# Early values, held queries and a turned route product in a one-core attention and mixture kernel

## The chip, the core and the metric

The kernel runs on one core of one Trainium2 chip. The metric is the device time of one execution in microseconds (us). Engines are called by their profile names: PE (matrix products; PEld is its weight load), DVE (vector), ACT (scalar), POOL (general), and SP, which here only issues transfers. The kernel before takes 1147.56 us (median of 3 runs, 1145.31 to 1148.12).

## The reference, cut to what matters

Everything is float32. Three stages follow each other:

```python
# 1. delta-rule attention: 4 batches x 8 heads, 768 positions, head width 48
k_n = k / (norm(k) + 1e-6)
for t in range(768):
    y[t] = q[t] @ state
    state += beta[t] * outer(k_n[t], v[t] - k_n[t] @ state)
# 2. dense layer on 3072 tokens: 384 -> 2048 -> 384
h = x @ w_in;  g = maximum(0.01 * h, h);  z = g @ w_out
# 3. mixture of 8 experts (384 -> 1024 -> 384), the best one for each token
logits = z @ w_gate;  eom = 1 / (1 + exp(-(z @ w_output_gate)))
out[token] = softmax(logits)[best] * eom[best] * (relu(z @ w1[best]) @ w2[best])
```

The 16 route columns (8 of `w_gate`, 8 of `w_output_gate`) are multiplied into the second dense weight: `w_out @ w_route` is 2048 x 16, and is kept as 16 more columns of `w_out`, so that one product gives both z and the route logits. That small product, `w_out @ w_route`, is the route product below.

## The kernel before, in words

The 768 positions are cut into 6 groups of 128. In each group the recurrence is solved in closed form. A group has these steps: `diag_scores` (128 small 32x32 products of keys with themselves, into PSUM), `norms` (DVE: a transpose, then nine small steps, among them the lengths of the keys), `invert` (a triangular inverse of 32x32 blocks, 2 opening operations and 31 pairs of them, L290 and L294), `inverse` (DVE, L656: turns the result for PE), `scores` of keys and of queries (L882), `ks` (what the state already answers, subtracted from the values by DVE at L664), seven `solve` stages (L939 and L948, with copies at L524 and L678 and subtractions at L676 between them), `outputs` (L964, L959) and `new_state` (L973). The dense layer of a group, 96 pieces (L990 for `w_in`, L1010 for `w_out`), is spread among the attention steps of the next group by the list `ORDER`. The experts run last, tile by tile.

Group 0 has no dense work beside it. DVE does its inverse; POOL does the inverse of all later groups. PE does, in this order: 14 warm-up products (L1026), diag_scores(0), the product that sorts beta (L1030), the key scores and query scores of group 0, the route product (L1049: 48 products, each with a 128x128 piece of `w_out` as the weight and 16 columns moving), the seven solve stages of group 0, outputs(0), diag_scores(1), and then the list of group 0.

SP issues transfers in program order: keys of group 0, beta, queries of group 0 (L330), the route weights, `w_out` transposed (L351, in six parts, each pair waiting for the pair before), values of group 0 (L334, L337), then keys of group 1, `w_in` and more. The values of group 1 (`v_sb[1]`) are issued after the first attention outputs have been moved (L305) and `w_out` has been issued (L376).

Before POOL inverts group 1 it multiplies the values of group 1 by the key lengths (`scale_v`, L450). Three semaphores matter: `v_scaled` counts groups whose values are scaled, `diag_mm` groups whose small products have ended, `inv_step` steps of the inverse. The product of `solve` stage 0 of group g waits for the turned inverse (`tdt_ready`) and for the subtracted values (`r_ready`).

Of the kernel before, what the change touches and what calls it, by code (L numbers as in the profile page):

```python
# [14 lines left out]
P = 128  # L15
# [6 lines left out]
BS = 32  # L22
# [8 lines left out]
DM = H * D  # L31
KD = DM // P
F1 = 2048
NF1 = F1 // P
# [3 lines left out]
NL = 2 * NE  # L38
# [5 lines left out]
NW = 4  # L44
WARM_UP = 14
STAGES = 2 * NB - 1
# [98 lines left out]
def build(nc, kt, qt, k_rows, v_rows, k_blocks, beta_blocks, w_in, w_out, w_out_t, w_route, w1, w2, out):  # L145
    with ExitStack() as ctx:
        def sb(name, shape, dt=F32):
            return ctx.enter_context(nc.sbuf_tensor(name, shape, dt))

        def sem(name):  # L150
            return ctx.enter_context(nc.semaphore(name))
# [15 lines left out]
        v_sb = [views[n].rearrange("p (a r d) -> p a r d", a=2, r=R) for n in ("v0", "v1")]  # L167
# [22 lines left out]
        late = sb("late", [P, sum(late_sizes.values())])  # L190
# [9 lines left out]
        wout = sb("wout", [P, NF1, DM + NL])  # L200
        wroute = sb("wroute", [P, KD, NL])

        mask2 = sb("mask2", [P, 2, P])
        upper = sb("upper", [P, P])
        ones = sb("ones", [P, P])
# [38 lines left out]

        consts = sem("consts"); zeroed = sem("zeroed"); masks_ready = sem("masks_ready"); wroute_mm = sem("wroute_mm"); weights_ready = sem("weights_ready")
        kt_loaded = sem("kt_loaded"); qt_loaded = sem("qt_loaded"); k_loaded = sem("k_loaded"); beta_loaded = sem("beta_loaded")
        state_clear = sem("state_clear"); kt_ordered = sem("kt_ordered"); diag_mm = sem("diag_mm")
# [24 lines left out]
        def clear_x(eng, g):  # L272

            if g >= 1:
                eng.wait_ge(tdt_ready, g)
            eng.memset(x_flat, 0.0).then_inc(inv_step, 1)
# [41 lines left out]
        def _(sp):  # L318
# [9 lines left out]
            def load_qt(c):  # L328
                for a in range(2):
                    sp.dma_start(qts[a * HI:a * HI + D, :, :].rearrange("d (b r) t -> d b (r t)", b=B),  # L330
                                 qt[:, c, a].rearrange("b d r c t -> d b (r c t)")).then_inc(qt_loaded, 16)
# [24 lines left out]
            for b in range(B):  # L356
                sp.dma_start(beta_in[b * NP:(b + 1) * NP, :, :], beta_blocks[b].rearrange("c x i -> x c i")).then_inc(beta_loaded, 16)
            load_qt(0)
            sp.dma_start(wroute[:, :, :], w_route.rearrange("(k p) n -> p k n", p=P)).then_inc(route_loaded, 16)
            load_halves(woutT, w_out_t, woutT_loaded)  # L360
            load_rows(v_sb[0], v_rows, 0, v_loaded[0])
            sp.wait_ge(state_clear, 1)
            for dst in (kts, qts):
# [8 lines left out]
            for i in range(4):  # L372
# [3 lines left out]
                sp.dma_start(wout[:, f, 0:DM], w_out.rearrange("(f p) n -> p f n", p=P)[:, f, :]).then_inc(wout_loaded[i % 2], 16)  # L376
            load_rows(v_sb[1], v_rows, 1, v_loaded[1])
            wait(state_mm, 1)
# [43 lines left out]
        def _(pool):  # L422
# [44 lines left out]
            for a in range(2):  # L467
                mqa = mq[:, a * R:(a + 1) * R, :]
                pool.tensor_tensor(mqa, mqa, mask2[:, a:a + 1, :].broadcast_to([P, R, P]), ALU.mult).then_inc(q_masked, 2)
            clear_x(pool, 1)  # L470
            scale_v(1)
            invert(pool, 1)
            for g in range(NG):
# [33 lines left out]
        def _(act):  # L507
# [65 lines left out]
            ins.then_inc(v_scaled, 1)  # L573
            act.wait_ge(wroute_mm, 1)
            act.copy(wout[:, :, DM:DM + NL], hp[:, 1, 0:NF1 * NL].rearrange("p (f n) -> p f n", f=NF1)).then_inc(weights_ready, 1)
            for s in range(STAGES):
                solve(0, s)
            copy_y(0, 0)
            move_y(act, 0, 0, XT_PARTS[FIRST_MOVES:])
# [42 lines left out]
        def _(dve):  # L622
            def norms(g):

                dve.wait_ge(diag_mm, g + 1)
                if g >= 1:
                    dve.wait_ge(inv_step, INV * g)
                banks = x2p if g < 2 else hp
                dve.transpose(g_sb, banks[:, :, :].rearrange("p a (r j) -> p j a r", r=R)).then_inc(diag_ready, 1)  # L629
# [118 lines left out]
            def assign(i):  # L748
# [18 lines left out]
                assert n[0] == GATE + ASSIGN[i], n[0]  # L767

            dve.memset(views["state"], 0.0).then_inc(state_clear, 1)
            clear_x(dve, 0)  # L770
# [43 lines left out]
            n = [0]  # L814
# [40 lines left out]
        def _(pe):  # L855
# [159 lines left out]
            def ranks(i):  # L1015
# [6 lines left out]
                pe.matmul(bank[:, (B + lo) * NE:(B + hi) * NE], ones[:, :], ohv, start=True, stop=True).then_inc(rank_mm, 1)  # L1022

            pe.wait_ge(consts, 12)
            for n in range(WARM_UP):
                pe.matmul(hp[:, 1, 0:P], ones[:, :], ident[:, :], start=True, stop=True)  # L1026
            diag_scores(0)
# [10 lines left out]
            for s in range(4):  # L1038
# [4 lines left out]
                scores(score_banks(s), s, qts).then_inc(q_mm, 1)  # L1043
            pe.wait_ge(route_loaded, 16)
            for i in range(2):
                pe.wait_ge(woutT_loaded[i], 16 * KD)
            for f in range(NF1):
                for k in range(KD):
                    ins = pe.matmul(hp[:, 1, f * NL:(f + 1) * NL], woutT[:, k, f * P:(f + 1) * P], wroute[:, k, :],  # L1049
                                    start=(k == 0), stop=(k == KD - 1))  # L1050
            ins.then_inc(wroute_mm, 1)
            for s in range(STAGES):
                solve(0, s)
            outputs(0)
            diag_scores(1)
# [91 lines left out]
```

## Time and profile before

| | us |
|---|---|
| median of 3 runs | 1147.56 |
| the profiled execution | 1145.75 |
| its span | 1144.0 |
| PE busy | 1079.9 (94%) |
| DVE, POOL, ACT busy | 317.3, 281.5, 182.2 |

PE is busy for 94% of the span. In the forty slices of the page (28.6 us each) its busy share is lowest in three places: the first slice (6 tenths), the sixth (143 to 172 us, 5 tenths), and a late one where the experts begin (5 tenths). The granted PE clock of the page is below full speed in the first three slices (8, 5 and 6 tenths), in the sixth (7), and once late (8). Busy time does not tell what a change is worth; the chain of waits at those places does.

### The profile page before, as it was taken

Reading aid. Unit: us, or ns where it says so; the run is one execution under the profiler, and the core shown is the slowest. Engines: PE = TensorE matmul, PEld = TensorE weight load, DVE = VectorE, ACT = ScalarE, POOL = GpSimd, SP = SyncE. Lnnn points to the kernel's source line nnn. Section 1 sums busy time; section 2 is a strip of 40 time slices with the busy share of each in tenths; the row PEclk is TensorE's granted clock in tenths of the full one; section 3 lists DMA queues with packets and bytes.
Section 4 is the critical chain, followed back from the end, with each engine's and each line's share of the span. In section 5 each row is a group of like instructions: output and inputs, shape, how many; then the busy total and the mean of one; then the engine's idle time right before and its main releaser. Section 6 shows DMA issues by size and latency. Waiting matters only on the chain.

```text
span 1144.0 us, 23955 instructions
## 1 busy us (share of the span) xinstructions
PE 1079.9 (94%) x10353; PEld 846.0 (74%) x10353; DVE 317.3 (28%) x758; ACT 182.2 (16%) x357; POOL 281.5 (25%) x419
## 2 busy tenths in 40 slices
PE   6989958999999999999999999999599999999996
PEld 5878647767776877686786877767387887887884
DVE  4734033244140623153232511201311111111110
ACT  2312011211311212121211211101010101101100
POOL 0301830581183107610381100100411110110110
PEclk8569979999999999999999999999899999999998
DMA  8527010511220213020200019200244441011110
GB/s 204 165 50 201 7 29 3 112 26 32 53 61 0 57 29 86 1 53 6 57 1 1 30 27 369 96 7 0 84 149 145 147 143 34 30 39 34 34 35 16
DMA packets 65944, 75.90 MB, mean 66 GB/s; under 512 B 23119, under 2 KB 53553, under 8 KB 65824
## 3 DMA queue, kind: packets, MB, share of 16 engines
q1 hardware_dynamic: 58480, 50.77, 17.4%
q0 software_dynamic: 6912, 23.63, 5.7%
q8 instruction: 71, 1.16, 0.4%
q10 hardware_dynamic: 464, 0.20, 0.1%
q14 instruction: 17, 0.14, 0.0%
HBM read 58.55 MB, written 11.83 MB: 62 GB/s over the span
## 4 chain that ended last, share of the span: by engine, by line
PE 78%; POOL 8%; issue 8%; DVE 3%; DMA 2%; SPq 1%; ACT 0%; POOLq 0%; DVEq 0%
PE x2p L1010 19%; PE hp L990 18%; PE x2p L1100 13%; PE hp L1110 13%; PE att L948 3%; POOL arena L294 3%; POOL arena L290 3%; PE att L939 3%; PE att L882 2%; PE att L964 2%; PE att L959 2%; DVE arena L294 1%; DVE arena L290 1%; PE att L914 1%; PE hp L1084 1%
## 5 line engine op out<-in xcount | busy, mean ns | idle before, releaser
L1010 PE MATMUL x2p<-wout,late 128*128 128x400 f32 x768 | 269.9, 504 | 0.0
L1010 PEld LDWEIGHTS x2p<-wout,late 128*128 128x128 f32 x768 | 142.8, 190 | 102.1 <-issue 0.9
L1100 PEld LDWEIGHTS x2p<-arena 128*128 128x128 f32 x1344 | 156.9, 194 | 8.1 <-ACT arena L602 1.0
L1100 PE MATMUL x2p<-arena 128*128 128x128 f32 x1344 | 157.2, 278 | 0.6 <-ACT arena L602 0.6
L1110 PE MATMUL hp<-arena 128*128 128x384 f32 x448 | 149.1, 486 | 0.0
L990 PE MATMUL hp<-arena,win 128*128 128x256 f32 x576 | 134.6, 389 | 1.4 <-DVE arena L629 1.4
L990 PE MATMUL hp<-late,win 128*128 128x256 f32 x576 | 130.2, 384 | 0.0
L990 PEld LDWEIGHTS hp<-arena,win 128*128 128x128 f32 x576 | 109.4, 194 | 18.4 <-issue 1.5
L990 PEld LDWEIGHTS hp<-late,win 128*128 128x128 f32 x576 | 109.6, 192 | 16.6
L1110 PEld LDWEIGHTS hp<-arena 128*128 128x128 f32 x448 | 82.9, 190 | 51.9
L707 DVE SCALAR_TENSOR_TENSOR late<-late 128x512 f32<-128x512 f32 x96 | 71.7, 747 | 155.2 <-ACT late L541 154.9
L497 POOL DMA_INDIRECT out<-arena,token x28 | 27.9, 998 | 263.0 <-DVE arena L851 263.0
L541 ACT COPY late<-hp 128x512 f32<-128x512 f32 x96 | 56.2, 585 | 218.8 <-PE hp L990 218.8
L294 POOL TENSOR_TENSOR arena<-arena 128x31 f32<-128x31 f32 (+15 forms) x155 | 86.4, 557 | 12.1
L290 POOL TENSOR_TENSOR arena<-arena 128x31 f32<-128x31 f32 (+15 forms) x155 | 85.3, 551 | 12.2
L458 POOL DMA_INDIRECT slots<-late,slot_i x24 | 23.7, 989 | 252.0 <-DVE slot_i L766 246.1
L450 POOL TENSOR_TENSOR arena<-arena,nrm_rows 128x1536 f32<-128x1536 f32 x5 | 13.8, 2762 | 245.7 <-DVE dd L648 191.7
L851 DVE TENSOR_SCALAR arena<-hp,weight 128x384 f32<-128x384 f32 x28 | 17.3, 618 | 175.8 <-PE hp L1110 175.8
L712 DVE COPY lg<-x2p 128x16 f32<-128x16 f32 x24 | 4.2, 175 | 213.1 <-PE x2p L1010 213.1
L939 PE MATMUL att<-arena 32*32 32x48 f32 x1536 | 43.1, 215 | 18.2 <-DVE arena L664 15.0
L617 ACT ACTIVATE arena<-x2p 128x512 f32<-128x512 f32 x28 | 16.7, 597 | 271.6 <-PE x2p L1100 271.6
L939 PEld LDWEIGHTS att<-arena 32*32 32x32 f32 x1536 | 39.4, 115 | 27.6 <-issue 27.5
(135 smaller groups left out, 831.9 us busy)
## 6 DMA issues: line engine op xcount, KB each, us to landing
arena<-in_w SPq DMA_DIRECT2D x8, 1536.0 KB, 16.7
arena<-in_w POOLq DMA_DIRECT2D x8, 1536.0 KB, 9.1
arena<-slots SPq DMA_DIRECT2D x29, 193.0 KB, 2.3
arena<-in_qt SPq DMA_DIRECT2D x12, 384.0 KB, 6.6
late<-in_w_out_t SPq DMA_DIRECT2D x6, 512.0 KB, 6.2
win<-in_w_in SPq DMA_DIRECT2D x6, 512.0 KB, 4.4
wout<-in_w_out SPq DMA_DIRECT2D x4, 768.0 KB, 5.5
arena<-in_kt SPq DMA_DIRECT2D x7, 384.0 KB
```

The lines of the kernel that those rows point to most:

```text
L290: eng.tensor_tensor(pv, x_sb[:, 0:n_c, j:j + 1].broadcast_to([P, n_c, n_i]), g_sb[:, j:j + 1, j + 1:BS].broadcast_to([P, n_c, n_i]), ALU.m ...
L294: eng.tensor_tensor(xv, xv, pv, ALU.subtract).then_inc(inv_step, 1)
L458: pool.indirect_dma_start(slots[:, :], bass.IndirectOffsetOnAxis(slot_i[:, s:s + 1].bitcast(U32), 0), rows[:, s, :], None).then_inc(rows_s ...
L497: pool.indirect_dma_start(out, bass.IndirectOffsetOnAxis(token[:, 0:1].bitcast(U32), 0), y_sb, None, bounds_check=N - 1, oob_is_err=False) ...
L541: act.copy(ht[:, 2 * m:2 * m + 2, :].rearrange("p f t -> p (f t)"), hp[:, m % 2, :]).then_inc(h_copied, 1)
L707: dve.scalar_tensor_tensor(hv, hv, 0.01, hv, ALU.mult, ALU.max).then_inc(h_ready, 1)
L939: ins = pe.matmul(att[blk, 2 * half + a, (r - half * RH) * D:(r - half * RH + 1) * D], tdt[blk, a * R + r, :], v_sb[g % 2][blk, a, r, :], ...
L948: ins = pe.matmul(att[blk, 2 * half + a, (r - half * RH) * D:(r - half * RH + 1) * D], mk[rows_in[a], a * R + r, blk], w_sb[rows_in[a], a, ...
L990: ins = pe.matmul(hp[:, m % 2, j * PAIR_T:(j + 1) * PAIR_T], win[:, k, f * P:(f + 1) * P], xt[g % 2][:, k, pair * PAIR_T:(pair + 1) * PAIR ...
L1010: ins = pe.matmul(x2p[:, t, 0:DM + NL], ht[:, f, t * P:(t + 1) * P], wout[:, f, :], start=(f == 0), stop=(f == NF1 - 1))
L1100: ins = pe.matmul(x2p[:, m // 4, (m % 4) * P:(m % 4 + 1) * P], w1_sb[e % NW][:, k, m * P:(m + 1) * P], xt2[:, k, :], start=(k == 0), stop= ...
L1110: ins = pe.matmul(hp[:, 0, 0:DM], h2[:, m, :], w2_sb[e % NW][:, m, :], start=(m == 0), stop=(m == NF2 - 1))
```

## The change

It has five parts. (1) The values of group 1 are loaded right after `w_out` transposed, ahead of group 1's keys, and no longer after `w_out`. POOL inverts group 1 first and scales its values afterwards; `norms` of group g now also waits until the values of group g-1 are scaled. (2) SP waits until diag_scores(0) has ended before it issues the queries of group 0, and then the rest; the values of group 0 move ahead of `w_out` transposed. (3) The route product is turned round: the route weights, padded to 32 columns, are the weight, and 512 columns of `w_out` transposed move; four such products write four strips of 32 partitions of one PSUM bank. 12 products take the place of 48. ACT copies the bank, PE turns it back with four 128x128 transposes, and ACT copies the 16 wanted columns of each piece. (4) The route product stands after solve stage 0 of group 0, and the transposes after stage 2; before, it stood ahead of all stages. (5) The warm-up is 4 products of 384 columns; before, 14 of 128.

```diff
-WARM_UP = 14
+WARM_UP = 4
...
-        wroute = sb("wroute", [P, KD, NL])
+        wroute = sb("wroute", [P, KD, BS])
+        route_t = late[:, KD * F1:KD * F1 + 4 * P]
...  (SP)
+            wait(diag_mm, 1)
             load_qt(0)
-            sp.dma_start(wroute[:, :, :], w_route.rearrange("(k p) n -> p k n", p=P)).then_inc(route_loaded, 16)
+            wait(state_clear, 2)
+            sp.dma_start(wroute[:, :, 0:NL], w_route.rearrange("(k p) n -> p k n", p=P)).then_inc(route_loaded, 16)
+            load_rows(v_sb[0], v_rows, 0, v_loaded[0])
             load_halves(woutT, w_out_t, woutT_loaded)
-            load_rows(v_sb[0], v_rows, 0, v_loaded[0])
-            sp.wait_ge(state_clear, 1)
+            load_rows(v_sb[1], v_rows, 1, v_loaded[1])
...
-            load_rows(v_sb[1], v_rows, 1, v_loaded[1])
             wait(state_mm, 1)
...  (POOL)
+            invert(pool, 1)
             scale_v(1)
-            invert(pool, 1)
...  (ACT)
-            act.wait_ge(wroute_mm, 1)
-            act.copy(wout[:, :, DM:DM + NL], hp[:, 1, 0:NF1 * NL].rearrange("p (f n) -> p f n", f=NF1)).then_inc(weights_ready, 1)
             for s in range(STAGES):
                 solve(0, s)
+                if s == 0:
+                    act.wait_ge(wroute_mm, 1)
+                    act.copy(route_t, hp[:, 0, :]).then_inc(route_copied, 1)
+                if s == 2:
+                    act.wait_ge(route_turned, 1)
+                    act.copy(wout[:, :, DM:DM + NL].rearrange("p (c j) n -> p c j n", c=4),
+                             hp[:, 1, :].rearrange("p (j c n) -> p c j n", j=4, c=4)[:, :, :, 0:NL]).then_inc(weights_ready, 1)
...  (DVE, norms)
                 if g >= 1:
                     dve.wait_ge(inv_step, INV * g)
+                    dve.wait_ge(v_scaled, g)
...  (PE)
+                for k in range(KD):
+                    for c in range(4):
+                        ins = pe.matmul(hp[c * BS:(c + 1) * BS, 0, :], wroute[:, k, :], woutT[:, k, c * 4 * P:(c + 1) * 4 * P],
+                                        start=(k == 0), stop=(k == KD - 1))
...
-                pe.matmul(hp[:, 1, 0:P], ones[:, :], ident[:, :], start=True, stop=True)
+                pe.matmul(hp[:, 1, 0:DM], ones[:, :], padrows[:, 0:DM], start=True, stop=True)
...
             for s in range(STAGES):
                 solve(0, s)
+                if s == 0:
+                    route_products()
+                if s == 2:
+                    pe.wait_ge(route_copied, 1)
+                    for j in range(4):
+                        ins = pe.transpose(hp[:, 1, j * P:(j + 1) * P], route_t[:, j * P:(j + 1) * P], ident[:, :])
+                    ins.then_inc(route_turned, 1)
```

PE from its start to the outputs of group 0, before (`late` holds `w_out` transposed, `att` the attention's PSUM):

```order
L1026 MATMUL hp<-ident,ones 128x128 x14
L872 MATMUL x2p<-arena 32x32 x128
L1030 MATMUL hp<-beta_in,perm 128x192
L882 MATMUL att<-arena 128x128 x64
L1049 MATMUL hp<-wroute,late 128x16 x48
L939 MATMUL att<-arena 32x48 x32
L948 MATMUL att<-arena 32x48 x32
L939 MATMUL att<-arena 32x48 x32
L948 MATMUL att<-arena 32x48 x32
```

The same stretch of PE after:

```order
L1048 MATMUL hp<-padrows,ones 128x384 x4
L882 MATMUL x2p<-arena 32x32 x128
L1052 MATMUL hp<-beta_in,perm 128x192
L892 MATMUL att<-arena 128x128 x64
L949 MATMUL att<-arena 32x48 x32
L1042 MATMUL hp<-late,wroute 32x512 x12
L958 MATMUL att<-arena 32x48 x32
L949 MATMUL att<-arena 32x48 x32
L1073 MATMUL hp<-ident,late 128x128 x4
L958 MATMUL att<-arena 32x48 x32
```

The 48 narrow route products are gone from between the scores and the first solve stage; 12 wide ones follow stage 0, and 4 transposes follow stage 2.

SP from its start to the keys of group 1, before:

```order
L354 DMA arena<-in_kt 48x4x512 x2
L357 DMA beta_in<-in_beta_blocks 32x6x32 x4
L330 DMA arena<-in_qt 48x4x512 x2
L359 DMA wroute<-in_w_route 128x3x16
L351 DMA late<-in_w_out_t 128x1024 x6
L334 DMA arena<-in_v_rows 128x4x192
L337 DMA arena<-in_v_rows 32x4x192 x4
L364 DMA arena<-arena 16x2048 x2
L321 DMA arena<-in_kt 48x4x512
```

And after (a wait for diag_scores(0) stands between rows 2 and 3, which the list does not show):

```order
L356 DMA arena<-in_kt 48x4x512 x2
L359 DMA beta_in<-in_beta_blocks 32x6x32 x4
L332 DMA arena<-in_qt 48x4x512 x2
L363 DMA wroute<-in_w_route 128x3x16
L336 DMA arena<-in_v_rows 128x4x192
L339 DMA arena<-in_v_rows 32x4x192 x4
L353 DMA late<-in_w_out_t 128x1024 x6
L336 DMA arena<-in_v_rows 128x4x192
L339 DMA arena<-in_v_rows 32x4x192 x4
L368 DMA arena<-arena 16x2048 x2
L323 DMA arena<-in_kt 48x4x512
```

The values of group 0 moved ahead of `w_out` transposed, and the values of group 1 came in behind it.

## Rows read from the trace of the kernel before

**Rows 1.** Waits of PE, whole span: total us, times, longest us.
```profile
PE att L939 <- DVE arena L664: 15.0, 2, 12.3
PE x2p L872 <- issue: 8.8, 2, 7.6
PE hp L872 <- issue: 6.5, 3, 2.2
```

**Rows 2.** Chain of waits, 0 to 140 us: start, us, what.
```profile
103.10 8.14 DMA arena<-in_v_rows
111.39 2.76 POOL arena L450
```

**Rows 3.** Timeline, 86 to 171 us: start, us, engine line op, [idle before].
```profile
87.41 0.19 DVE L648 TENSOR_TENSOR dd<-tmp,beta 128x32 f32<-128x32 f32 x1
...
111.38 2.77 POOL L450 TENSOR_TENSOR arena<-arena,nrm_rows 128x1536 f32<-128x1536 f32 x1 [54.05 <-DMA arena<-in_v_rows]
114.11 0.70 POOL L283 TENSOR_TENSOR arena<-dd,ones 128x32 f32<-128x32 f32 x1
...
139.62 0.17 DVE L712 COPY lg<-x2p 128x16 f32<-128x16 f32 x1 [10.57 <-PE x2p L1010]
142.97 2.78 PE L990 MATMUL hp<-arena,win 128*128 128x256 f32 x12
...
154.99 2.00 DVE L656 STREAM_TRANSPOSE arena<-arena 128x1024 f32<-128x1024 f32 x1 [15.19 <-POOL arena L294]
158.01 2.77 PE L939 MATMUL att<-arena 32*32 32x48 f32 x64 [12.26 <-DVE arena L664]
160.71 4.17 PE L990 MATMUL hp<-arena,win 128*128 128x256 f32 x12
166.29 2.86 PE L990 MATMUL hp<-arena,win 128*128 128x256 f32 x12
169.08 1.55 PE L939 MATMUL att<-arena 32*32 32x48 f32 x64
```

**Rows 4.** Timeline, 3 to 80 us.
```profile
5.16 17.23 SPq L351 DMA_DIRECT2D late<-in_w_out_t  x6
8.05 1.84 PE L872 MATMUL x2p<-arena 48*32 48x32 f32 x195
17.45 0.86 PE L872 MATMUL x2p<-arena 48*32 48x32 f32 x61 [7.56 <-issue]
29.72 17.07 PE L1049 MATMUL hp<-wroute,late 128*128 128x16 f32 x96
29.89 0.32 SPq L321 DMA_DIRECT2D arena<-in_kt  x1
49.48 2.53 PE L939 MATMUL att<-arena 32*32 32x48 f32 x58 [2.69 <-DVE arena L656]
72.32 6.49 PE L964 MATMUL att<-arena 128*48 128x128 f32 x64 [0.66 <-DVE arena L678]
```

**Rows 5.** Transfer queues, instruction fetches: windows 14 to 15, then 80 to 81 us.
```profile
q8 instruction: 1, 0.02, 6.7%
q8 instruction: 1, 0.02, 5.8%
```

**Rows 6.** Windows: PE, PEld, DVE, ACT, POOL busy, PEclk (1.00 is 2.4 GHz), DMA, GB/s.
```profile
14.00:15.00 1.00, 0.00 (x0) 0.00 (x0) 0.00 (x0) 0.00 (x0) 0.00 (x0) 0.50 1.09 426
73.00:74.00 1.00, 1.00 (x12) 0.99 (x10) 0.00 (x0) 0.00 (x0) 0.00 (x0) 0.50 0.00 0
81.00:82.00 1.00, 0.19 (x13) 0.08 (x9) 0.00 (x0) 0.00 (x0) 0.00 (x0) 1.00 0.29 67
213.00:255.00 42.00, 41.56 (x303) 30.94 (x302) 15.37 (x43) 6.84 (x11) 36.47 (x66) 1.00 0.24 59
```

**Rows 7.** Timeline: PE at 117, 82 and 298 us.
```profile
117.93 21.66 PE L1010 MATMUL x2p<-wout,late 128*128 128x400 f32 x64
82.46 1.10 PE L872 MATMUL x2p<-arena 48*32 48x32 f32 x106 [1.27 <-issue]
298.64 3.70 PE L964 MATMUL att<-arena 128*48 128x128 f32 x64
```

More of the change, by code:

```diff
@@ L245, in build @@
         consts = sem("consts"); zeroed = sem("zeroed"); masks_ready = sem("masks_ready"); wroute_mm = sem("wroute_mm"); weights_ready = sem("weights_ready")
+        route_copied = sem("route_copied"); route_turned = sem("route_turned")
         kt_loaded = sem("kt_loaded"); qt_loaded = sem("qt_loaded"); k_loaded = sem("k_loaded"); beta_loaded = sem("beta_loaded")
@@ L767, in assign @@
                 assert n[0] == GATE + ASSIGN[i], n[0]
+            dve.memset(wroute[:, :, :], 0.0).then_inc(state_clear, 1)
             dve.memset(views["state"], 0.0).then_inc(state_clear, 1)
@@ L1022, in ranks, with route_products @@
                 pe.matmul(bank[:, (B + lo) * NE:(B + hi) * NE], ones[:, :], ohv, start=True, stop=True).then_inc(rank_mm, 1)
+            def route_products():
+                pe.wait_ge(route_loaded, 16)
+                for i in range(2):
+                    pe.wait_ge(woutT_loaded[i], 16 * KD)
+                pe.wait_ge(beta_ready, 1)
+                for k in range(KD):
+                    for c in range(4):
+                        ins = pe.matmul(hp[c * BS:(c + 1) * BS, 0, :], wroute[:, k, :], woutT[:, k, c * 4 * P:(c + 1) * 4 * P],
+                                        start=(k == 0), stop=(k == KD - 1))
+                ins.then_inc(wroute_mm, 1)
             pe.wait_ge(consts, 12)
             for n in range(WARM_UP):
-                pe.matmul(hp[:, 1, 0:P], ones[:, :], ident[:, :], start=True, stop=True)
+                pe.matmul(hp[:, 1, 0:DM], ones[:, :], padrows[:, 0:DM], start=True, stop=True)
             diag_scores(0)
@@ L1043, in _ @@
                 scores(score_banks(s), s, qts).then_inc(q_mm, 1)
[L1044 to L1051, printed above, removed]
             for s in range(STAGES):
                 solve(0, s)
+                if s == 0:
[5 more added lines that the diff above has]
+                    ins.then_inc(route_turned, 1)
             outputs(0)
```

## The prediction

> **What bounds the kernel now.** I read the waits of PE first, because PE is busy for 94% of the span and only its pauses can be won cheaply. Two stand out [rows 1]: 12.3 us for DVE's L664 ahead of a solve stage, and 7.6 us of "issue" inside the small products of diag_scores. The others ask for nothing that this change touches, or are small. I then followed the chain of waits backwards from the first pause [rows 2]: it runs over the transfer of group 1's values (8.14 us) and POOL's scaling of them into POOL's inverse. The timeline shows the same thing with its slack [rows 3]. DVE had the lengths and `dd` of group 1 ready at 87.60 (87.41 + 0.19), yet POOL stood for 54.05 us until 111.38, when the values had landed. Its inverse ran from 114.11 until DVE could turn it at 154.99, which is 40.9 us. PE ended its last covered piece at 145.75 (142.97 + 2.78) and waited 12.26 us, to 158.01. So in this stretch the lateness of one transfer is on the path, through an inverse that does not use the transferred data at all.
>
> The second pause is in the opening [rows 4]. PE began the small products when the keys landed, at 8.05, did 195 of 256 passes in 1.84 us, stood for 7.56 us and ended at 18.31 (17.45 + 0.86). DVE had to wait for them, and everything of group 0 hangs on DVE from there: norms, then the inverse, then L656, until PE starts solve stage 0 at 49.48. All other PE work of this stretch lies inside DVE's, the old route product too (29.72 to 46.79).
>
> **Part 1: the values of group 1 and POOL's order.** The inverse can begin when `dd` is ready and no longer needs the values. 87.60 + 40.9 = 128.5, and scaling adds 2.77, so 131.3. Who needs it: DVE turns the inverse after the copy that ends at 139.79 [rows 3], and L664 needs the scaled values when `ks` has ended, where L990 begins, at 142.97. Both come after 131.3, with 11.3 us of slack for the inverse. DVE's turn then ends at 141.8, and PE goes on at 145.75. What is late next is PE itself: nothing waits. So 12.26 us go. Behind the wait PE ran at the lower clock: L939 took 2.77 us against 1.55 later, and 12 passes of L990 took 4.17 against 2.86 [rows 3]. Without the pause there is no reason for the drop, so 1.22 + 1.31 = 2.53 more go. Sum of part 1: -14.8 us. The bounds are -10 (a wait of some us remains because POOL works beside a busier DVE) and -15.
>
> The inverse now lies beside the scores, masks and dense pieces. The nearest row for that is group 2's: from 213 to 255 POOL was busy for 36.47 us while DVE was busy for 15.37 [rows 6], and group 2's waits on L664 come to only 15.0 - 12.3 = 2.7 us [rows 1], about what a 41 us inverse leaves. I take no stretch. The new wait of `norms` for scaled values stands behind work that is done long before, except in group 2, where the scaling ends at 131 and norms(2) comes some 40 us later; it costs nothing. The same 768 KB of values is moved earlier, into a stretch where SP reaches the keys of group 1 at about the same time as now (below).
>
> **Part 2: the queries held.** The 7.56 us pause has no data wait. In it, at 14 to 15 us, one 16 KB instruction packet came in, while the DMA engines were full (share 1.09) [rows 5, 6]. The same kind of pause at 81.2 us, with DMA engines at a share of 0.29, lasted only 1.27 us, again with one such packet at its start [rows 5 to 7]. I read the long pause as code that queues behind the queries, the route weights and `w_out` transposed. With those held back only keys and beta are in flight until about 8 us, so I give the pause 1.4 us. The keys may land up to 1 us sooner; I take 0.7, and the four wide warm-up products must not outlast that (8 passes of 384 columns at 0.846 ns a column, from 21.66 us for 64 passes of 400 [rows 7], are 2.6 us at full clock and 5.2 at half; PE starts them near 3.1, so they end by 8.3 at the worst). Diag_scores then ends near 7.35 + 1.84 + 1.4 + 0.8 = 11.4, which is 6.9 us sooner than 18.31. Bounds: 0 (the pause stays) and -8.5 (it vanishes). The inverse on DVE, its turn, and so solve stage 0 move with it: stage 0 begins near 42.6.
>
> The Trainium skill, "Runtime: NRT & Kernel Launch", section "Instruction fetch mechanics", says that code comes in 16 KiB blocks over a DMA queue of the sequencer, at a cost that is mostly hidden. The packet size agrees; that it is hidden does not fit a 7.56 us pause under full DMA engines. If it were always hidden, the pause would have another cause and part 2 would gain nothing, which is rival B.
>
> What stands behind SP's new wait: queries, values of group 0, `w_out` transposed and all that follows, issued from about 11.5. The query scores end at 29.72 now, where the route product begins [rows 4]; their data then needs some 7 us, so they can end near 24, and ACT's scaling of the values follows, well inside DVE's inverse, which lasts to 42. `w_out` transposed is issued from about 15.3, now 5.16; if its issue takes the same 17.23 us and its landing 8 more, it is there by 41, ahead of the route product at 45. Keys of group 1 are issued at 29.89 now [rows 4]; they come a few us later and are needed after 70.
>
> **Parts 3 and 4: the route product moves onto the path.** The old one cost nothing: it lay under DVE's inverse. The new one stands between solve stages 0 and 1, where PE is the bound. It has 12 products, 24 passes of 512 columns. Alone and one after another these take 24 x 512 x 0.846 ns = 10.4 us at full clock and 20.8 at half. But they write four separate strips of 32 partitions. The row nearest to that is L964, 128 partitions deep with alternating halves: 64 passes of 128 columns in 6.49 us at clock 0.50 [rows 4, 6], 101 ns each where one by one they would need 217, so two go abreast. With four strips I take four abreast: 20.8 / 4 = 5.2 us at half clock, the clock of the stretch up to the outputs (0.50 at 73 us) [rows 6]; at L939's 43 ns a pass (2.53 us for 58) the first stage ran at it too. Bounds: 2.6 us (four abreast, full clock) and 20.8. The copies between the stages hide about nothing of it. I take +5.3 with the switch. The four transposes, 8 passes of 128 columns, are 0.9 us at full and 1.7 at half; I take +1.2. ACT's two added copies (about 0.6 and 0.4 us) lie beside PE.
>
> The Trainium skill, "TensorEngine Tiling (Array Packing)", section "Theoretical Speedup", gives up to four times for a dimension of at most 32. The row shows 2.1 for two strips, so the trace agrees for two; no row has four full-depth strips.
>
> The dense 5 us may lift PE's clock for the stages behind it. At full clock a stage is 1.55 us against 2.77 [rows 3], and the outputs 3.70 against 6.49 [rows 4, 7]; DVE's subtractions then bind. At most it gives 9 us, at least 0. The outputs saw 0.50 behind more than 20 us of solve stages [rows 4, 6], so stages alone do not hold the clock up, and I take only the first ones: -2.0.
>
> The 168 instructions fewer on PE (40 of warm-up, 128 of the route product, weight loads counted) shift every later code boundary; issue pauses at L872 sum to 15.3 us with the long one [rows 1], so that can give or take 2. I take 0.
>
> **Sum.** -14.8 - 6.9 + 5.3 + 1.2 - 2.0 = -17.2. The profiled execution took 1145.75 us with a span of 1144.0, so 1128.5. The median of the runs is 1.8 us above that execution; I put the forecast at 1129.5.
>
> **Rivals.** A, the route product runs one strip after another. Against it: L964. Then it costs some 6 us at half clock and the rest at full, about 13.5 in place of 5.3: 1137.5. At half clock throughout, 1145. B, the opening pause stays, since it is not the queued transfers that cause it, and SP's work starts 7 us later for nothing: 1136.5. For it: the cause is read from one packet in one window. C, the clock stays up from the route product through the outputs: -9 in place of -2, so 1122.5. Against it: the clock of the outputs behind 20 us of stages. D, slower than before: POOL's inverse of group 1 is stretched by DVE, on whose wide operations it now lies. Up to 11.3 us of stretch are free, beyond that each us counts, and beyond 11.3 + 17.2 = 28.5 us (an inverse of over 69 us, 1.7 times as long) the kernel is slower than before; doubled, to 82 us, it gives 1129.5 + 40.9 - 11.3 = 1159. Against it: group 2's inverse under 15.4 us of DVE work [rows 6]. The Trainium skill, "SBUF — State Buffer", section "Who interferes with whom", has VectorE and GpSimd exclude each other for whole instructions in some modes; by that rule, with as much DVE work here as beside group 2 and every microsecond of it holding POOL up, 15.4 - 11.3 = 4 us would reach PE; group 2's row shows no such loss.
>
> **How the numbers follow.** Forecast 0.68, A 0.08, B 0.13, C 0.08, D 0.03. The range is 1121 to 1138: it takes in B, C and the mild form of A. 0.3% (3.4 us) is about what a measurement of this kernel can tell from no change. Faster 0.95; same 0.03 (the hard form of A); slower 0.02 (most of D).
>
> **What would show it.** Right: POOL's first inverse operation within 1 us of DVE's L648 step in group 1; no PE wait on L664 there; diag_scores(0) ended before 12.5; L664's only wait is group 2's 2.7 us; solve stage 0 near 42.6; the 24 wide passes in 4 to 7 us. Wrong: an issue pause over 4 us in the opening (B), the wide passes over 9 us (A), an inverse over 52 us (D), clock 1.00 through the outputs of group 0 (C).

## The result: 0.8% faster, where 1.6% was forecast

| | before | after |
|---|---|---|
| median of 5 runs, us | 1146.73 | 1136.96 |
| lowest to highest | 1142.84 to 1148.12 | 1136.56 to 1144.26 |
| the profiled execution | 1145.75 | 1136.56 |
| its span | 1144.0 | 1134.8 |

The ratio of the medians is 0.9924, with a 95% interval of 0.9901 to 0.9946; the forecast was 0.9843 (1129.5 to 1147.56). The direction was right and the time lies inside the range, but the span fell by 9.2 us where the sum had 17.2. So 8 us of the forecast gain have to be found.

**The profile after.** The waits of PE come first, since they answer to [rows 1] (columns: total us, times, longest us; the subtraction L664 is now L673, the turned inverse L656 is L665, diag_scores L872 is L882, the outputs L959 and L964 are L969 and L974).

```profile
PE att L949 <- DVE arena L665: 19.0, 1, 19.0
...
PE hp L882 <- issue: 9.2, 4, 2.7
PE x2p L882 <- issue: 5.2, 3, 2.2
...
PE att L949 <- DVE arena L673: 3.1, 1, 3.1
...
PE att L969 <- issue: 2.0, 1, 2.0
```

The 12.3 us wait on the subtraction is gone, and only group 2's is left, 3.1 us. The wait of 19.0 is the opening one: PE has nothing to do while DVE inverts group 0, and the old route product had merely filled it. The issue pauses tell the rest. Before, they summed to 8.8 + 6.5 = 15.3 at L872, of which 7.6 were the opening one. After, the opening one is 2.2, and yet L882 and L969 still sum to 16.4. About 14.2 us of pauses now stand behind the opening, where there were 9.9 (15.3 less 7.6, and 1.3 at L948 and 0.9 at L959).

The timeline of PE after, opening, group 1 and group 2, against [rows 3, 4, 7] (start, us, engine line op, xpasses, idle before):

```profile
7.83 2.01 PE L882 MATMUL x2p<-arena 48*32 48x32 f32 x215 [0.39 <-DMA arena<-in_kt]
12.01 0.56 PE L882 MATMUL x2p<-arena 48*32 48x32 f32 x41 [2.17 <-issue]
...
43.73 2.77 PE L949 MATMUL att<-arena 32*32 32x48 f32 x64 [19.03 <-DVE arena L665]
46.43 4.78 PE L1042 MATMUL hp<-late,wroute 128*32 128x512 f32 x24
51.14 1.55 PE L958 MATMUL att<-arena 32*32 32x48 f32 x64
...
68.68 6.47 PE L974 MATMUL att<-arena 128*48 128x128 f32 x64 [0.66 <-DVE arena L687]
...
80.92 0.31 PE L882 MATMUL x2p<-arena 48*32 48x32 f32 x18 [2.09 <-issue]
...
144.41 1.55 PE L949 MATMUL att<-arena 32*32 32x48 f32 x64
...
176.83 1.28 PE L882 MATMUL hp<-arena 48*32 48x32 f32 x128 [0.77 <-ACT late L544]
180.76 1.54 PE L882 MATMUL hp<-arena 48*32 48x32 f32 x128 [2.65 <-issue]
184.32 6.72 PE L969 MATMUL att<-arena 112*112 112x128 f32 x32 [2.03 <-issue]
190.98 3.70 PE L974 MATMUL att<-arena 128*48 128x128 f32 x64
...
408.38 0.34 PE L882 MATMUL hp<-arena 48*32 48x32 f32 x28 [1.90 <-issue]
408.65 5.41 PE L969 MATMUL att<-arena 112*112 112x128 f32 x32
```

Everything up to 176.83 is as forecast or better. Then come 128 passes, a pause, 128 passes, a pause. A pass is a weight load and a matmul, so 128 passes are 256 instructions of 64 bytes, 16 KB, the size of one instruction packet. The same places of the kernel before:

```profile
192.97 1.61 PE L872 MATMUL hp<-arena 48*32 48x32 f32 x169 [0.77 <-ACT late L541]
196.83 1.01 PE L872 MATMUL hp<-arena 48*32 48x32 f32 x87 [2.25 <-issue]
197.77 5.28 PE L959 MATMUL att<-arena 112*112 112x128 f32 x32
...
414.88 2.36 PE L872 MATMUL hp<-arena 48*32 48x32 f32 x256
417.16 1.56 PE L959 MATMUL att<-arena 112*112 112x128 f32 x12
419.63 2.44 PE L959 MATMUL att<-arena 112*112 112x128 f32 x20 [0.91 <-issue]
```

Following one marker after another through both traces shows where the gain went back (after minus before, us):

| PE begins | before | after | difference |
|---|---|---|---|
| solve stage 0, group 0 | 49.48 | 43.73 | -5.75 |
| outputs(0) | 72.32 | 68.68 | -3.64 |
| diag_scores(1) | 78.74 | 75.08 | -3.66 |
| `ks` of group 1 | 139.42 | 138.15 | -1.27 |
| diag_scores(2) | 192.97 | 176.83 | -16.14 |
| outputs L964, L974 behind it | 202.99 | 190.98 | -12.01 |
| the same of the next group | 298.64 | 288.12 | -10.52 |
| diag_scores(4) | 414.88 | 404.36 | -10.52 |
| outputs behind it | 422.00 | 414.00 | -8.00 |
| end of the span | 1144.0 | 1134.8 | -9.2 |

Two stretches win: the opening 3.66 and group 1's inverse 14.87 (16.14 - 1.27). The other stretches together lose 9.3 us (18.5 - 9.2). Of these 2.4 stand around diag_scores(1), 4.1 at diag_scores(2) and 2.5 at diag_scores(4), 9.0 in all; 1.2 are won again behind. The other 1.5 stand in group 2: its wait for POOL is 0.3 longer, and the L949 behind it took 2.77 us where L939 took 1.82. No instruction was added in any of these places.

Theory: the change has 176 fewer instructions on PE (10353 matmuls before, 10265 after, a weight load with each). That moves the ends of the 256-instruction blocks, and at diag_scores, 512 instructions in some 2.4 us, it decides how many fetches fall into the burst. Each costs about 2 us and a lower granted clock behind it. Main rival: the early inverse, or the denser opening, itself takes the time back (POOL, DVE or the transfers in the way). Second rival: differences between runs of one kernel.

### The profile page after: what moved, and what is told of

It is laid out like the page before. It is cut to its first block, busy times and chain, and to the rows that moved or that the text cites. A ratio compares the mean times of both kernels' runs of the same rounds, so it can differ in the third digit from the quotient of the medians.

```text
span 1134.8 us, 23784 instructions
## 1 busy us (share of the span) xinstructions
PE 1064.3 (94%) x10265; PEld 825.1 (73%) x10265; DVE 318.3 (28%) x759; ACT 182.4 (16%) x358; POOL 283.9 (25%) x419
## 4 chain that ended last, share of the span: by engine, by line
PE 78%; issue 9%; POOL 8%; DVE 4%; DMA 1%; SPq 0%; POOLq 0%; ACT 0%; DVEq 0%
PE x2p L1020 19%; PE hp L1000 18%; PE x2p L1121 13%; PE hp L1131 13%; POOL arena L296 3%; POOL arena L292 3%; PE att L958 3%; PE att L949 3%; PE att L892 2%; PE att L974 2%; PE att L969 2%; DVE arena L296 1%; DVE arena L292 1%; PE att L924 1%; PE hp L1105 1%
## 5 line engine op out<-in xcount | busy, mean ns | idle before, releaser
L296 POOL TENSOR_TENSOR arena<-arena 128x31 f32<-128x31 f32 (+15 forms) x155 | 89.2, 576 | 12.2
L292 POOL TENSOR_TENSOR arena<-arena 128x31 f32<-128x31 f32 (+15 forms) x155 | 85.2, 549 | 12.2
L949 PE MATMUL att<-arena 32*32 32x48 f32 x1536 | 41.4, 211 | 24.3 <-DVE arena L665 19.0
L949 PEld LDWEIGHTS att<-arena 32*32 32x32 f32 x1536 | 37.8, 112 | 33.7 <-issue 33.7
```

The source lines that it names most:

```text
L292: eng.tensor_tensor(pv, x_sb[:, 0:n_c, j:j + 1].broadcast_to([P, n_c, n_i]), g_sb[:, j:j + 1, j + 1:BS].broadcast_to([P, n_c, n_i]), ALU.m ...
L296: eng.tensor_tensor(xv, xv, pv, ALU.subtract).then_inc(inv_step, 1)
L949: ins = pe.matmul(att[blk, 2 * half + a, (r - half * RH) * D:(r - half * RH + 1) * D], tdt[blk, a * R + r, :], v_sb[g % 2][blk, a, r, :], ...
```

## The experiments

Each ran in five rounds against the kernel before, whose median was 1148.2 to 1148.8 us in these sessions, 1.5 to 2.0 us above the one in the table. Ratios are the comparison; times are given beside them. Places and pauses are read from one profiled execution of each kernel.

**e1_values: part 1 alone**, in the kernel before.

```diff
             load_halves(woutT, w_out_t, woutT_loaded)
+            load_rows(v_sb[1], v_rows, 1, v_loaded[1])
...  (POOL)
-            scale_v(1)
             invert(pool, 1)
+            scale_v(1)
...  (DVE, norms)
+                    dve.wait_ge(v_scaled, g)
```

> The kernel before with part 1 alone: the values of group 1 loaded early, POOL inverting ahead of scaling. PE's instructions are those of before, to the last one. Theory (the size was missed because fewer instructions on PE moved the places at which its code is fetched): the 14.8 us of part 1 come out at group 2's small products and stay, minus at most 2 us at group 2's own wait, so 1131 to 1134 us, faster than the whole change. Rival 1 (an early inverse of group 1 itself gives time back later, by POOL working beside DVE): about 1137 to 1140, as the whole change. Rival 2 (part 1 is worth only what the whole change was): -9, so 1138.

Measured: 1134.34 us (1132.74 to 1136.25), ratio 0.9882 (0.9864 to 0.9900). One part alone beats the whole change. Its trace keeps the long opening pause and has no stall in group 1; diag_scores(2) begins 14.8 us sooner than before, and everything behind it has the pauses of before at their old places (not always the same clock behind them: the outputs' L960 at 281.10 took 6.21 us, where L959 took 3.75 before):

```profile
178.20 1.61 PE L873 MATMUL hp<-arena 48*32 48x32 f32 x169 [0.77 <-ACT late L541]
182.11 1.14 PE L873 MATMUL hp<-arena 48*32 48x32 f32 x87 [2.30 <-issue]
...
403.48 2.35 PE L873 MATMUL hp<-arena 48*32 48x32 f32 x256
405.77 1.56 PE L960 MATMUL att<-arena 112*112 112x128 f32 x12
407.94 2.44 PE L960 MATMUL att<-arena 112*112 112x128 f32 x20 [0.61 <-issue]
```

The first rival falls for the early inverse: nothing takes its gain back. The second is weak as well: the whole interval lies below that of the full change (0.9901 to 0.9946), if only just.

**e8_values_late: all but part 1.** The kernel after, with the load and POOL's order of before.

```diff
             load_halves(woutT, w_out_t, woutT_loaded)
-            load_rows(v_sb[1], v_rows, 1, v_loaded[1])
...  (SP, behind w_out)
+            load_rows(v_sb[1], v_rows, 1, v_loaded[1])
...  (POOL)
-            invert(pool, 1)
             scale_v(1)
+            invert(pool, 1)
```

> The changed kernel without part 1: the values of group 1 are issued behind w_out, POOL scales before it inverts. Theory: the opening gains 2 to 4 us, the pauses moved by the shorter code give 4 to 7 back, and the 12 us wait on group 1's inverse is there: 1146 to 1152 us, no faster than before. Rival (the parts of the opening are worth something by themselves): 1141 to 1145.

Measured: 1152.26 us (1147.9 to 1154.89, 12 runs), ratio 1.0035 (1.0020 to 1.0050). Without part 1, parts 2 to 5 together make the kernel 0.35% slower. In its trace diag_scores(1) begins at 79.92, with an issue pause of 2.4 us at L958 ahead of it, 4.8 us later than in after, whose PE program is the same. The two halves add up: 0.9882 x 1.0035 = 0.9917, and the whole change has 0.9924.

**e2_pad44: the blocks put back.** 44 tiny products ahead of the solve stages of group 0, in the kernel after. They compute nothing that is used. 44 products are 88 passes, 176 instructions.

```diff
+            for n in range(44):
+                pe.matmul(hp[0:BS, 1, 0:16], ones[0:BS, 0:BS], ident[0:BS, 0:16], start=True, stop=True)
             for s in range(STAGES):
                 solve(0, s)
```

> The changed kernel with 44 tiny products (32x32 weight, 16 columns, 176 PE instructions with their weight loads) in the stretch where PE waits for the inverse of group 0, about 19 us long. They cost nothing where they stand and bring all later PE instructions back to the places that they have in the kernel before, counted in blocks of 256. Theory: the issue pauses behind 60 us fall from 14.2 us in sum to near before's 9.9, with less time at the lower clock behind them: 1131 to 1134 us. Rival (the pauses come from transfers that collide with the fetch, not from the place in the code): no change, 1136 to 1138.

Measured: 1133.55 us (1132.56 to 1133.94), ratio 0.9873 (0.9853 to 0.9893), span 1130.8. With work added, the kernel is 4.0 us shorter in span than after.

```profile
78.85 2.37 PE L882 MATMUL x2p<-arena 48*32 48x32 f32 x150
82.54 1.11 PE L882 MATMUL x2p<-arena 48*32 48x32 f32 x106 [1.32 <-issue]
...
179.43 1.61 PE L882 MATMUL hp<-arena 48*32 48x32 f32 x168 [0.77 <-ACT late L544]
183.18 1.14 PE L882 MATMUL hp<-arena 48*32 48x32 f32 x88 [2.14 <-issue]
184.25 6.48 PE L969 MATMUL att<-arena 112*112 112x128 f32 x32
```

The splits are those of before, 106 passes [rows 7] and 88 for 87, and one pause in place of two stands in diag_scores(2). The opening came out 3.8 us worse (diag_scores(1) at 78.85 against 75.08, with an issue pause of 2.4 us at L949 in a solve stage). From there to the end it is 7.8 us shorter than after (3.8 + 4.0), as much as was lost around the diag_scores (9.0 - 1.2). Place by place the match is near and not exact: 1.2 us come back at diag_scores(1), where 2.4 were lost, 2.9 at diag_scores(2) (4.1 lost), 3.1 at diag_scores(4) (2.5 lost), and 0.6 elsewhere. One thing is less than the theory had: L969 is slow here too (6.48), so the lower clock behind diag_scores(2) does not need the second pause.

**e3_pad64: the control.** The same edit with `range(64)`, 256 instructions, one whole block.

> The same with 64 tiny products, 256 PE instructions, one whole block. Theory: the places within the blocks are those of the changed kernel, so the time is too, 1136 to 1138 us, with the same pauses at the same products. Rival (more PE work or a busier PE in the wait is what helps): as with 44, 1131 to 1134.

Measured: 1138.53 us (1133.44 to 1141.76, 6 runs), ratio 0.9907 (0.9880 to 0.9934). Its pauses stand at the places of after (behind them 18, 128, L969's 32, 10, 28 and 46 passes, as there); only the 0.96 us pause of diag_scores(1) is not there, and one of 3.4 us stands in a solve stage instead.

```profile
184.49 1.54 PE L882 MATMUL hp<-arena 48*32 48x32 f32 x128 [2.00 <-issue]
188.05 6.80 PE L969 MATMUL att<-arena 112*112 112x128 f32 x32 [2.03 <-issue]
```

So tiny products do not help by being there. The intervals of ratios of e2 and e3 overlap a little (0.9880 to 0.9893), so the verdict rests on the places of the pauses and on the profiled executions: from the start of diag_scores(1) to the end they took 1052.0 us in e2, 1057.9 in e3 and 1059.7 in after.

**e12_before_shift: the shift alone.** The kernel before with 20 tiny products behind the route product: 80 more instructions leave the block ends where 176 fewer do (80 + 176 = 256).

```diff
+            pe.wait_ge(beta_ready, 1)
+            for n in range(20):
+                pe.matmul(hp[0:BS, 0, 0:16], ones[0:BS, 0:BS], ident[0:BS, 0:16], start=True, stop=True)
```

> The kernel before with 20 tiny products (80 PE instructions) behind the old route product, where PE waits 2.7 us for DVE. 80 more is 176 fewer, counted in blocks of 256, so this gives the old kernel the places of the changed one and nothing else. Theory: the pauses in diag_scores of groups 2 to 5 become those of the changed kernel (18, 128, 32, 10, 28, 46 passes behind them) and the kernel loses 3 to 7 us: 1151 to 1155 against 1148. Rival (place does not matter): 1147 to 1149.

Measured: 1154.76 us (1151.01 to 1158.93, 12 runs), ratio 1.0050 (1.0031 to 1.0068). PE in diag_scores(2) and its other pauses:

```profile
198.21 1.28 PE L872 MATMUL hp<-arena 48*32 48x32 f32 x129 [0.77 <-ACT late L541]
201.57 1.54 PE L872 MATMUL hp<-arena 48*32 48x32 f32 x127 [2.09 <-issue]
205.41 6.28 PE L959 MATMUL att<-arena 112*112 112x128 f32 x32 [2.30 <-issue]
...
429.55 0.46 PE L872 MATMUL hp<-arena 48*32 48x32 f32 x28 [2.70 <-issue]
```

They stand where those of after stand, to a single pass, in a kernel that has none of the change. It costs 0.5%, 5.7 us by the ratio and 6.5 by the medians. The products themselves lie in PE's wait for DVE. Its profiled execution is the slowest of the twelve and 13.2 us longer than that of before: 3.0 of them by the start of diag_scores(1), with an issue pause of 3.8 us at L939, then 2.3 at diag_scores(1), 3.4 at diag_scores(2) and 4.8 at diag_scores(4), the three places where after lost time too. So not all of the price is diag_scores, but most of it is.

**e6_no_hold: part 2 undone.** `- wait(diag_mm, 1)` on SP, nothing else.

> The changed kernel without SP's wait for the small products: the queries are issued at once, all else the same. Theory: the pause in diag_scores(0) is 5 to 7 us again, not 2.2, solve stage 0 begins 3 to 6 us later, and the kernel takes 1139 to 1143 us. Rival (the pause does not come from the queries in flight): pause near 2 us, 1136 to 1138.

Measured: 1142.39 us (1140.29 to 1145.00, 6 runs), ratio 0.9943 (0.9925 to 0.9962), span 1142.0.

```profile
18.57 0.70 PE L881 MATMUL x2p<-arena 48*32 48x32 f32 x41 [8.39 <-issue]
```

The pause is back (8.39 us against 2.17 with the wait, one line apart), and solve stage 0 begins at 50.41 instead of 43.73. This shows the cause that the prediction read from one packet: with the transfers in flight the pause is some 6 us longer. That it is the fetch that they hold up is still read from the packet. In time it is 5.4 us by the medians and 2.2 by the ratios, whose intervals overlap; the trace is the surer witness.

**e4_route_early: the route product under DVE's inverse again**, ahead of stage 0. It cannot begin before `w_out` transposed has landed.

```diff
+            route_products()
             for s in range(STAGES):
                 solve(0, s)
-                if s == 0:
-                    route_products()
```

> The changed kernel with the 12 wide route products ahead of solve stage 0 of group 0, where PE waits 19 us for DVE, and not behind it; the four transposes stay. The number of PE instructions does not change. Theory: the 4.8 us of the products leave the path and the clock is up for stage 0 too (1.55 for 2.77 us), so solve stages end 5 to 6 us sooner; of this the clock behind may take 2 back: 1130 to 1133 us. Rival (w_out transposed lands too late, near 40 us or later, and the products then hold stage 0 up): 1134 to 1138.

Measured: 1132.32 us (1131.08 to 1134.41, 4 runs), ratio 0.9857 (0.9837 to 0.9878).

```profile
38.52 4.47 PE L1042 MATMUL hp<-late,wroute 128*32 128x512 f32 x24 [12.72 <-DMA late<-in_w_out_t]
44.03 1.55 PE L949 MATMUL att<-arena 32*32 32x48 f32 x64 [1.04 <-DVE arena L665]
```

The 24 passes end at 42.99, before DVE is ready, and stage 0 runs at 1.55 us instead of 2.77. The outputs of group 0 begin at 66.17 instead of 68.68. The pauses stay at the places of after.

**e5_early_pad44** (e4 with the 44 tiny products) and **e7_early_pad22** (with 22, half way, 88 instructions).

> Route products ahead of solve stage 0 and, ahead of them, 44 tiny products (176 PE instructions), so that all later code stands at its old places within the blocks of 256. Theory: diag_scores(1) begins 5 us or so sooner than in the kernel with the values early alone, the pauses behind are those of the kernel before, and both gains add up: 1128 to 1131 us. Rival (what the opening gives goes away at group 2's wait for its inverse or in pauses whatever their place): 1132 to 1134.

> As with 44 tiny products, but with 22 (88 PE instructions), so that the blocks end at other places, between those of the two kernels. Theory: the place within the block alone sets the issue pauses, so the sum of the pauses differs from both; by how much I can't say, 1128 to 1136 us. Rival: the time follows the number of added products and lies between 0 and 44 added.

Measured: e5 1127.62 us (1126.52 to 1128.88), ratio 0.9817 (0.9800 to 0.9835); e7 1130.99 us (1130.37 to 1131.76), ratio 0.9848 (0.9831 to 0.9865). The full shift again gains some 4.6 us; half of it moves the pauses to still other places (62, 44, 54, 72 and 90 passes behind them) and gains about nothing clear of noise beside e4's 0.9857. So it is not the number of instructions that counts but where the block ends fall.

**e9_split_early44, e10_after_split, e11_early_split: the burst taken apart.** diag_scores of groups 2 to 5 is cut into four parts of 64 passes with a piece of the dense layer between them. e10 is after with this alone, e11 is e4 with it, e9 is e5 with it.

```diff
-            out.append(("diag", g + 2, 0))
+            for part in range(4):
+                out.append(("diag", g + 2, part))
+                if part < 3:
+                    mlp(0.5)
...  (diag_scores)
-                for r in range(R):
+                for r in range(R) if part is None else range(4 * part, 4 * part + 4):
```

> The fastest so far (route products ahead of stage 0, 44 tiny products) with diag_scores of groups 2 to 5 cut into four parts and one dense piece (4 PE instructions of 0.34 us a pass) between two parts. Theory: PE then takes 256 instructions in some 2.5 us there, about as long as a fetch, so the four pauses of about 2 us go and with them the time at the lower clock in the outputs behind: 1117 to 1124 us. Rival (the pause comes with these products as such, or norms start later and the inverse is waited for instead): 1126 to 1131.

> The changed kernel with only diag_scores of groups 2 to 5 cut into four parts, one dense piece between two. No tiny products, so the code stands at the changed kernel's places. Theory: if the missing 7 us were lost in these pauses and the clock behind them, they come back wherever the blocks end: 1126 to 1131 us. Rival: 1135 to 1138.

> Route products ahead of stage 0, diag_scores cut into four, no tiny products. Theory: as with 44 tiny products within 3 us, 1118 to 1127 us, since the place in the block no longer matters behind the opening. Rival (the place still matters): 4 to 5 us slower than with 44, as before the cut.

Measured: e10 1131.72 us (1130.16 to 1135.39), ratio 0.9850 (0.9824 to 0.9876); e11 1124.30 us (1122.17 to 1125.11), ratio 0.9779 (0.9755 to 0.9803); e9 1121.11 us (1120.57 to 1122.89), ratio 0.9760 (0.9736 to 0.9784), the lowest median of all. e10 came out just above the range expected for it, the other two inside theirs. The timeline of e9 at diag_scores(2), from the second of the four parts on:

```profile
173.00 0.76 PE L885 MATMUL hp<-arena 48*32 48x32 f32 x64
173.69 0.94 PE L1024 MATMUL x2p<-wout,late 128*128 128x400 f32 x2
174.56 0.84 PE L885 MATMUL hp<-arena 48*32 48x32 f32 x64
175.33 0.94 PE L1024 MATMUL x2p<-wout,late 128*128 128x400 f32 x2
176.20 0.76 PE L885 MATMUL hp<-arena 48*32 48x32 f32 x64
176.88 3.75 PE L973 MATMUL att<-arena 112*112 112x128 f32 x32
```

There is no pause between the parts, and the outputs' L973 takes 3.75 us, as the same products do in after at 284.44, behind another diag_scores, against 6.72 at 184.32. In e10 and e11 they take 3.72 and 3.75 us here. The waits of PE:

```profile
PE x2p L885 <- issue: 9.3, 3, 3.9
...
PE att L953 <- DVE arena L676: 5.1, 1, 5.1
...
PE hp L885 <- issue: 0.5, 2, 0.3
```

The hp products of groups 2 to 5 lose 0.5 us to issue pauses, where after loses 9.2. e11 shows that the tiny products are hardly needed once the burst is cut: it is 2 to 3 us from e9, with overlapping intervals. In e10 the opening was 8 us worse than in after (outputs of group 0 at 76.79 against 68.68, with an issue pause of 3.8 us in a solve stage), and still it is faster. What is left is diag_scores(1), which was not cut and lost 3.9 + 3.5 us in e9, and group 2's wait for POOL's inverse, grown from 3.1 to 5.1, most likely since PE now arrives sooner.

## Why the prediction was right and wrong, step by step

**Part 1, right to a tenth.** Forecast -14.8, measured -14.87. POOL began the inverse at 85.40, 0.08 us after DVE's `dd` was ready (85.13 + 0.19), and ended it at 128.03, 42.6 us against 40.9. The stretch that rival D needed is 1.7 us, and 11.3 were free.

```profile
85.40 0.26 POOL L285 TENSOR_TENSOR arena<-dd,ones 128x32 f32<-128x32 f32 x1 [33.83 <-DVE dd L657]
...
127.76 0.27 POOL L296 TENSOR_TENSOR arena<-arena 128x31 f32<-128x31 f32 x1
127.99 2.77 POOL L453 TENSOR_TENSOR arena<-arena,nrm_rows 128x1536 f32<-128x1536 f32 x1
```

**Part 2, right in cause, 1.2 us short.** Stage 0 moved by 5.75 us where 6.9 were forecast. The pause left is 2.17 us and not 1.4: I had taken the 1.27 us pause at 81.2 for the price of a fetch past free DMA engines, but of the seven pauses in diag_scores of after only one is shorter (0.96) and the others are 1.9 to 2.65. The keys landed at 7.83, only 0.2 us sooner. e6 refutes rival B: the transfers caused what the pause had above some 2 us.

**The route product, right.** The 24 passes took 4.78 us; the forecast was 5.3 with the switch. One after another they would have taken 10.4 us even at full clock, and the granted clock was 0.55 in the window from 46 to 51, so four strips do run abreast, and rival A falls. The Trainium skill, "TensorEngine Tiling (Array Packing)", section "Theoretical Speedup", gives up to four for a dimension of at most 32; 10.4 / 4 = 2.6 at full clock and 5.2 at half, and the 4.78 us lie near the second, so the trace agrees. The transposes took 0.66 us and not 1.2, because they need one pass each where I had counted two.

**The clock of the stages, right in size, with 1.3 us that are not clock.** From stage 0 to the outputs it is 24.95 us, of which 5.4 are new; 19.5 against 22.84 is -3.3 where I had -2.0. But the kernel before has an issue pause in this stretch, which the profiled execution of after has not:

```profile
64.21 4.40 PE L948 MATMUL att<-arena 64*32 64x48 f32 x97 [1.32 <-issue]
```

Without it -2.0 is left, as forecast, and that is net of four new waits for DVE's L685, 1.9 us in all. The outputs still ran at half clock (6.47 us), so rival C falls.

**The code boundaries: the step that failed.** The prediction had the mechanism and gave it 0 with bounds of 2 either way; it measured +7.8 behind the opening (9.0 - 1.2), and as much came back in e2. In the opening the boundaries gave 1.3 us in this execution (the 1.32 us pause above). Group 2's wait and the clock behind it add 1.5 to the 7.8, which makes the 9.3; the sum had nothing for them. So 17.2, plus 1.3 that the opening came out better, less 9.3 is the 9.2 that was measured. Three errors made it so small. I read "15.3 us of issue pauses" as a stock that a shift would only deal out anew, and did not ask where the new ends would fall, though it can be counted: diag_scores is exactly 512 instructions, so a block end at its middle puts a second fetch at its end. I priced a pause by its own length, without the low clock behind it (L969 of 6.72 and 5.41 us where it can be 3.75). And I said 168 instructions, where it was 176. A slip beside these: 1128.5 and the 1.8 us between the execution and the median make 1130.3, not 1129.5.

The Trainium skill, "Runtime: NRT & Kernel Launch", section "Instruction fetch mechanics", has blocks of 256 instructions at a cost that is mostly hidden. The block size agrees with the trace: 128 passes between two pauses. That it is mostly hidden agrees over the whole run: 10265 matmuls with their weight loads are some 80 blocks, and PE has eight issue pauses. In diag_scores(2), with no other transfer under way, it isn't hidden. Windows of after, the first two in diag_scores(2), the third at its end (columns as in [rows 6]):

```profile
178.00:179.00 1.00, 0.11 (x12) 0.00 (x0) 0.00 (x0) 0.00 (x0) 0.00 (x0) 1.00 0.06 16
179.00:180.00 1.00, 0.00 (x0) 0.00 (x0) 0.00 (x0) 0.00 (x0) 0.00 (x0) 1.00 0.00 0
184.00:185.00 1.00, 0.68 (x3) 0.68 (x4) 0.00 (x0) 0.00 (x0) 0.00 (x0) 0.50 0.00 0
```

In the first, PE stops, and the transfer queues show one packet of instructions and nothing else (0.06 of the DMA engines, at 178.4); in the second no engine and no transfer does anything. PE goes on at 180.76, 2.3 us or so behind the packet. The next packet moves at 181.85, and PE goes on at 184.32. So a block whose instructions PE runs in 1.54 us took 3.56 us here from one start to the next. Around the end of the second pause, in the third window, the granted clock is 0.50, the 1.2 GHz level.

**What stays open.** What PE waits for between the packet and its next product; no run shows it. Why group 2 lost 1.5 us: it does not take the change, as e12, with none of it, has a wait of 2.95 us and an L939 of 2.77 us there, while e1 has 2.71 and 1.80, and e5, with the early route product and the 44 tiny ones, 2.88 and 1.80. Which burst loses the clock differs even where PE's instructions are the same: the outputs behind diag_scores(3) took 3.75 us before and 6.21 in e1. L969 behind diag_scores(2) took 5.28 us before (there L959), 6.72 after, 6.48 in e2, with one, two and one pauses. The opening varies too: e8 has PE's program of after and yet an issue pause of 2.4 us in a solve stage, as e3 and e10 have one of 3.4 and 3.8, and diag_scores(1) began at 79.92 there, 80.41 in e3 and 78.85 in e2, against 75.08 in the profiled execution of after. That execution, at 1136.56 us, is the fastest of five (to 1144.26), so the opening's gain of 3.66 is likely its better side, and some of the kernel's spread probably comes from there. What decides it, no run here shows. The pauses of 3.9 and 3.5 us in e9's diag_scores(1) look like a fetch behind transfers, as in the opening of before, but no run took those transfers away.

## What to carry to other kernels

Count the instructions that a change adds to or takes from the engine that bounds the kernel, and find the places where it issues many short ones: the ends of the 256-instruction blocks move by that count, and a burst of 512 in 2.4 us can turn from one pause into two. Such a burst is better cut and laid between wide products, behind which the pauses all but went and the outputs ran at full clock (e9 to e11), than padded into a lucky place (e2). Test each part of a change alone: here one part alone (0.9882) beat the whole (0.9924), since the others' gain of 3.7 us in the opening, where it comes at all, was smaller than what their shift cost.

## What the runs showed of the hardware that I had not expected

At the end of a block of 256 instructions in diag_scores PE stood for 1.9 to 2.7 us in most cases, at diag_scores(2) of after with the DMA engines idle but for the 16 KB packet; with other transfers queued it stood for 7.3 to 8.4 us in the opening (before, e1, e6, e12). Twenty tiny products that lie in a wait, 80 instructions, made the kernel 0.5% slower (e12). Four strips of 32 columns at 128 rows took 3.97 (e6) to 5.16 us (e3, e8) for 24 passes of 512 float32 columns, where one strip after another would take 10.4 at full clock.
